# Masks, one w load and the identity issued by ScalarE after the first r and k, in a fused RWKV, MLP and gated convolution kernel

**Profiler page.** The page is one execution under the profiler, slowest core; times in us unless marked ns, Lnnn a source line. Parts: engine busy times, 40 slices in busy tenths (PEclk is TensorE's granted clock), DMA queues, the critical chain, the costliest instruction groups (busy, mean ns, idle before and its releaser), DMA issues.

```text
span 628.5 us, 22739 instructions
## 1 busy us (share of the span) xinstructions
PE 591.7 (94%) x10444; PEld 573.6 (91%) x10444; DVE 398.3 (63%) x672; ACT 218.0 (35%) x407; POOL 40.0 (6%) x67
## 2 busy tenths in 40 slices
PE   3758899999999999999999999999999999999997
PEld 3657799999999899999999999999999999999996
DVE  5987797884784774586584693577484362452626
ACT  4336545235243135125135134225233132221313
POOL 0000000300300200200300200200300200000000
PEclk9999799999999989999999999999999999999999
DMA  8551744031031030103112120003000000000001
GB/s 247 165 161 34 212 133 126 33 86 36 23 87 56 3 86 26 32 4 84 57 34 79 32 86 27 32 3 86 28 4 27 2 25 2 0 2 24 4 1 50
DMA packets 13328, 35.19 MB, mean 56 GB/s; under 512 B 1584, under 2 KB 7984, under 8 KB 11888
## 3 DMA queue, kind: packets, MB, share of 16 engines
q1 hardware_dynamic: 9776, 29.01, 16.1%
q10 hardware_dynamic: 3456, 4.72, 2.1%
HBM read 29.01 MB, written 4.72 MB: 54 GB/s over the span
## 4 chain that ended last, share of the span: by engine, by line
PE 85%; DVE 7%; issue 4%; ACT 2%; DMA 1%; DVEq 0%; SPq 0%; ACTq 0%
PE ps L840 85%; DMA w<-in_w_dram 1%; DVE gate L803 1%; DVE rk L627 1%; DVE rk_next L627 1%; DVE gate_last L803 1%; DVE at_next L686 0%; ACT x2s L475 0%; DVE us L760 0%; DVE wp L627 0%; ACT us L475 0%; DVE h L738 0%; DVE at L686 0%; ACT fk L499 0%; ACT xs L475 0%
## 5 line engine op out<-in xcount | busy, mean ns | idle before, releaser
L840 PE MATMUL ps<-us,ch 128*128 128x256 f32 x1296 | 165.5, 282 | 1.8 <-DVE us L760 1.4
L840 PE MATMUL ps<-hid,ch 128*128 128x256 f32 x1296 | 165.1, 282 | 0.0
L840 PEld LDWEIGHTS ps<-us,ch 128*128 128x128 f32 x1296 | 157.1, 188 | 3.7 <-DVE us L760 2.2
L840 PEld LDWEIGHTS ps<-hid,ch 128*128 128x128 f32 x1296 | 157.1, 188 | 1.0
L738 DVE SCALAR_TENSOR_TENSOR hid<-ps,hid 128x512 fp32r<-128x512 f32 x72 | 49.8, 692 | 149.0 <-ACT hid L571 148.5
L571 ACT ACTIVATE hid<-ps 128x512 fp32r<-128x512 f32 x72 | 42.9, 596 | 158.5 <-PE ps L840 158.4
L840 PE MATMUL ps<-rk 48*64 48x32 f32 (+1 forms) x2240 | 47.3, 243 | 17.4 <-DVE rk L627 12.9
L840 PEld LDWEIGHTS ps<-rk 48*64 48x64 f32 (+1 forms) x2240 | 44.0, 162 | 20.9 <-issue 19.0
L803 DVE SCALAR_TENSOR_TENSOR gate<-xf,cw,gate 128x256 f32<-128x256 f32 x132 | 57.1, 480 | 2.1 <-ACT gate L551 1.2
L627 DVE TENSOR_TENSOR rk<-rk,wp 112x1024 f32<-112x1024 f32 x35 | 43.3, 1236 | 10.1 <-PE ps L840 10.0
L840 PE MATMUL ps<-outw,x2s 128*128 128x384 f32 x198 | 37.6, 340 | 3.0 <-ACT x2s L475 1.7
(11 more groups left out here) (97 smaller groups left out, 629.2 us busy)
## 6 DMA issues: line engine op xcount, KB each, us to landing
rk<-in_rk_dram SPq DMA_DIRECT2D x7, 896.0 KB, 6.3
w<-in_w_dram SPq DMA_DIRECT2D x12, 448.0 KB, 3.9
vs<-in_v_dram SPq DMA_DIRECT2D x12, 384.0 KB, 6.5
rk_next<-in_rk_dram SPq DMA_DIRECT2D x5, 896.0 KB, 6.2
out_dram<-gate ACTq DMA_DIRECT2D x22, 192.0 KB, 1.9
gate<-in_moe_w_ch_dram SPq DMA_DIRECT2D x6, 384.0 KB, 3.2
xf<-in_moe_w_ch_dram SPq DMA_DIRECT2D x6, 384.0 KB, 3.2
gate<-in_moe_w_tok_dram SPq DMA_DIRECT2D x2, 384.0 KB, 7.6
```

Source lines behind the costliest of these rows:

```text
L840: return nc.tensor.matmul(out, lhsT, rhs, start=start, stop=stop, skip_group_check=True, **kw)
```

**Starting point.**

| | before |
|---|---|
| time, median of 3 runs | 630.59 us (629.99 to 630.98) |
| profiled execution, its own time | 630.29 us |
| span of the profiled execution | 628.5 us |
| TensorE matmul busy | 591.7 us, 94% |
| VectorE busy | 398.3 us, 63% |
| ScalarE busy | 218.0 us, 35% |
| chain that ended last | PE 85%, DVE 7%, issue 4%, ACT 2%, DMA 1% |
| DMA | 35.19 MB, mean 56 GB/s; 155 GB/s in the first 70 us |
| mean granted clock | 0.992 |

**Computes.**

```python
B, H, S, D = 4, 8, 768, 48
for t in range(S):                       # attention with a decayed state, per batch and head
    cur = u[:, :, None] * k[t] v[t]^T
    y[t] = r[t] (state + cur)
    state = w[t][:, None] * state + k[t] v[t]^T
x = y laid out as (B, S, 384)
h = relu(x^T w_tok1) w_tok2;  u = x + h^T            # 768 -> 256 -> 768 over the tokens
u = u + relu(u w_ch1) w_ch2                          # 384 -> 1536 -> 384
gate = sigmoid(causal conv of 5 taps over u)
out = (gate * (u w_val)) w_out
```

**Patch.** SyncE no longer issues the masks, the w of super-unit 1 and the identity. ScalarE issues them, in the order masks, w, identity, in F:0, after its wait for the first r and k and ahead of its first copy.

```diff
@@ -416,10 +416,7 @@
             sp.dma_start(ut[0:RD, :], u).then_inc(u_in, 16)
             load_rk(0)
             load_w(0)
-            sp.dma_start(own_masks[:, :], mask_d).then_inc(mask_in, 16)
-            sp.dma_start(ident[:, :], ident_d).then_inc(ident_in, 16)
             load_rk(1)
-            load_w(1)
             load_weight(0)
             load_rk(2)
             load_w(2)
@@ -484,6 +481,10 @@
             def first_operands(s):
 
                 act.wait_ge(rk_in[landing(s)], 16 * landings(s))
+                if s == 0:
+                    act.dma_start(own_masks[:, :], mask_d).then_inc(mask_in, 16)
+                    act.dma_start(w_sides[home(1)][0:RD, :], w[0, 1]).then_inc(decay_in[home(1)], 16)
+                    act.dma_start(ident[:, :], ident_d).then_inc(ident_in, 16)
                 need(act, lev_done[1], 4 * tenant(s))
```

**After the run.** Run time went up by 1.7%.

| | before | changed |
|---|---|---|
| median | 630.79 us (629.99 to 631.91, 6 runs) | 641.0 us (639.25 to 643.71, 6 runs) |
| profiled execution, its own time | 630.29 us | 640.18 us |
| span of the profiled execution | 628.5 us | 638.6 us |
| TensorE's first product | 10.74 us | 23.17 us |
| identity: issued, us to landing | 2.57, 7.0 | 8.00, 15.1 |

The ratio is 1.0166, with a 95% interval of 1.0137 to 1.0195: 10.2 us slower by the medians, against a forecast of 2.5 us.

A forecast was written before the change was run, and what follows sets the result against it. The prediction took the first 11 us, where the change acts, to be bound by latency, the delay travelling to the end. It summed 630.6 + 3.2 (late TensorE start) - 0.7 (pause) = 633.1 us, between 630.8 and 636.3.

The forecast's parts named there:

- What bounds the start: First 11 us: bound by latency; TensorE's first product at 10.74 us, its identity landed at about 9.6, some 1.1 us to spare.
- The identity's landing: Last of three in ScalarE's queue from 7.7 us: half of 285 GB/s gives 13.0, taken as 14; TensorE 3.2 us late.
- The first r, k and w: Ahead of the moved loads in SyncE's queue: they should land when they do now.
- ScalarE's first copy: Behind three issues of 0.4 to 0.7 us each: start pushed from 7.22 to 8.7 us, end to about 9.8.
- VectorE's first carry: After ScalarE's first copy, whose end moves to about 9.8 us: costs the carry some 0.5 us.
- Masks and the second w: Taken out of SyncE's queue with the identity, 736 KB in all; no cost was given for masks or w landing later.
- What comes back: TensorE's 2.72 us pause before 19.76, which no work releases, may swallow part of the delay: 0.7 us taken off.
- The way to no loss: ScalarE's queue nearly at full rate, identity in at about 11, pause ends as now: 630.6 us; within 0.2% had chance 0.23.

**Why the prediction was right in direction and wrong in size.**

The change costs 10.2 us (641.0 against 630.8) because TensorE's first instruction waits for the identity, which ScalarE now issues at 8.0 us, last of three loads and behind SyncE's backlog, so that it landed at 23.1 us instead of 9.6. TensorE's first product moved from 10.74 to 23.17 us. With the same loads, but TensorE waiting for the identity only where it first uses it, the kernel took 634.4 us; with the identity alone back in SyncE's queue 632.4; and the kernel before, with nothing but TensorE's start held to 25.35 us, took 642.0 (631.5 without that, in the same batch).

- **What bounds the start.** The prediction said that latency bounds the first 11 us, and that the identity had about 1.1 us to spare. Right: that small slack is why a later identity turned straight into a later start.
- **The identity's landing: the step that failed.** The prediction gave ScalarE's queue half of 285 GB/s from 7.7 us on, got 13.0 us, raised it to 14 for the larger packets of r and k, and had TensorE 3.2 us late. Measured: landing at 23.1, TensorE 12.4 us late. Two terms were wrong. The time before ScalarE's queue moves its first packet was put at nothing and was 5.0 us from the first issue (7.10 to 12.1). The share after that was put at half and was a quarter: 0.75 MB in 11.0 us, 68 GB/s of 274. Over the whole 16.0 us this is 47 GB/s, about a sixth.
- **The backlog.** SyncE had issued over 5 MB by 7.1 us, of which the DMA engines had moved 1.3; the other 3.9 MB are what ScalarE's loads shared with, and the identity landed shortly before the engines fell idle at 24.5 us. With SyncE's later loads held back the identity took 6.4 us instead of 15.1 in the same queue and order; issued first of the three, with the backlog there, it took 9.4. So both the backlog and its place behind masks and w count, the backlog more. (Each is one profiled execution; in two other kernels with the changed kernel's loads the identity took 15.7 and 14.5 us.)
- **The wait for the first packet.** In nine other profiled kernels in which ScalarE issued its first load at 7.0 to 7.7 us it was 4.7 to 5.3 us, whether 7.5 KB, 64 KB or 736 KB were issued, and also with SyncE's loads paced. With SyncE's loads held behind the second r and k it was 3.1 us, and 1.1 us with ScalarE's loads issued at 0.74 us, before any backlog. It goes with what is already under way; what sets it isn't shown.
- **Turns between the queues.** The Trainium skill, in "DMA: Bandwidth & Descriptors", section "Queues, rings and completion order", says that each DMA engine takes turns between its queues by whole packets. The trace agrees for part of the time: from 12.1 to 18.0 us ScalarE's queue moved 207 packets and SyncE's 215, but 0.49 MB against 1.05, as SyncE's packets are larger (with the identity issued first, 201 packets each from 12.2 to 17 us, 0.20 MB against 1.12). From 18.0 to 23.1 us they were 209 and 653, which equal turns alone don't give.
- **The first r, k and w.** Said to land as before. Right: VectorE's wait for the first w ended at 8.94 us against 8.77.
- **ScalarE's first copy.** Said to start at 8.7 us by the three issues. It started at 9.77: the 1.28 us table load, done at 0.74 us while waiting in the kernel before, came behind the issues. VectorE's first carry, said to be 0.5 us late, started at 10.98 instead of 9.38. Missed, but off the path here. With only the 7.5 KB of taps issued by ScalarE the table load moved in the same way, TensorE started 1.1 us late, and the time was unchanged (0.9988, 0.9965 to 1.0011).
- **Masks and the second w.** The prediction gave them no cost. In the changed kernel they had none, as the identity came after both. Alone they would have: with the identity waited for at its first use, VectorE stood until 18.1 us for the masks and 22.8 for w, and the kernel was still 0.58% slower, its later first product (12.45 us) included.
- **What comes back.** The prediction took 0.7 us off for TensorE's pause before 19.76 us. Of 12.4 us about 2.3 came back (spans 10.1 us apart). Pauses that no work releases fell from 9.3 to 3.1 us in the first 60 us, and other waits took up part of that. The step was right in kind and small in size. What a landing at 14 would have cost isn't known: a kernel whose first product was 2.5 us late, with the three loads issued by ScalarE at the very start, was no slower (0.9999, 0.9975 to 1.0023), while one with SyncE's later loads held and its first product at 14.4 us was 0.41% slower (0.07 to 0.75).
- **The way to no loss.** It named ScalarE's queue served nearly at full rate. With the backlog there the queue got 47 GB/s over its 16.0 us; even with SyncE's later loads held, where it got 179 GB/s once it had begun, the first product came at 14.4 us and the time was 0.41% over before.

Left open: how long the identity takes when it alone is issued by ScalarE, and what such a kernel costs. The one traced execution had it at 16.5 us and took 637.2 us, while the median of ten was 632.5.

**What to carry to other kernels.**

A small load that an engine's first instruction waits for belongs at the head of the line: a second queue was no way around a backlog of large loads, least of all when the load was issued after that backlog and behind other loads. When you estimate such a landing, count the time before the queue's first packet and take packets, not half of the rate, for its share; the time at which the whole backlog is through (24.5 us here, in the profile of the kernel before) is the cautious value. Wait for a constant where it is first used and not at the start of the engine. Look also at what a queue's early burst does to TensorE's pauses; pacing it gained 0.37% here with the same bytes.

**What the runs showed of the hardware that was not expected.**

- TensorE's early pauses depend on the backlog. Before, TensorE stopped after 222 products and went on at 19.76 us, after a pause of 2.72 us; with SyncE's later loads held or paced it ran through (0.23 us or less), and the next pause was longer (3.35 and 2.55 us instead of 1.69). The page lists 82 packets of a queue "instruction" of 16 KB each (1.34 MB), which share the DMA engines. The pauses follow them: in the kernel before such packets moved at 17.2 and 22.7 us and TensorE went on at 19.76 and 25.08; with the later loads held they moved at 14.7 and 22.8, and TensorE went on at 17.28 and 25.20; in the changed kernel with SyncE's later loads held until the identity was in, one moved at 21.7 and TensorE went on at 24.23. That is 2.4 to 2.6 us each time. No row names these packets as what TensorE waited for, so the cause is inferred from this match. The Trainium skill, in "Runtime: NRT & Kernel Launch", section "Instruction fetch mechanics", has instructions refilled in blocks of 16 KiB by DMA and calls the cost mostly hidden. If the inference holds, the trace doesn't agree for the first 26 us of the kernel before, where the two pauses take 4.4 us.
- The first packet of a second queue waits behind another queue's backlog: 4.7 to 5.3 us in ten kernels in which ScalarE's first issue came at 7.0 to 7.7 us, behind SyncE's loads; 1.1 us with none under way. After that the two queues move about equally many packets for some 6 us.
- A table load moves behind DMA issues that stand ahead of ScalarE's first activation: from 0.74 to 8.48 us, and back to 0.74 with one tiny activation at the start.
- An unused buffer of 4 bytes per partition made the kernel 1.0% faster (0.9899, 0.9837 to 0.9961; 4.8 us by the medians): products of 128x128 by 128x256 took 280 instead of 282 ns in the mean, 161.9 instead of 165.5 us busy per 1296. Small gains of any change that moves buffers should be measured against a version that moves them alone.
